# Three hidden-unit buffers and a reordered schedule in a fused attention and two-block MLP kernel

### Which function is being tuned?

```python
def _attn_ref(q, k, v, centroids):
    # q_n, k_n, c_n: rows scaled to length 1
    ...
    q_assign = np.argmax(np.einsum('bhsd,hcd->bhsc', q_n, c_n), axis=-1)
    k_assign = np.argmax(np.einsum('bhsd,hcd->bhsc', k_n, c_n), axis=-1)
    mask = q_assign[:, :, :, None] == k_assign[:, :, None, :]
    scores = np.where(mask, scale * np.matmul(q, k.transpose(0, 1, 3, 2)), -1000000000.0)
    attn = np.exp(scores - np.max(scores, axis=-1, keepdims=True))
    attn = attn / (np.sum(attn, axis=-1, keepdims=True) + 1e-09)
    return np.matmul(attn, v)                  # 2 x 8 heads x 768 x 64

def _moe_ref(x, w1, w2, w3, w_out):            # d_model 512, d_ff 1024
    return (((x @ w1) * (x @ w2)) @ w3) @ w_out

def _moe2_ref(x, w_in, w_out):                 # d_model 512, d_ff 2048
    h = x @ w_in
    return (h * np.clip(h + 3.0, 0.0, 6.0) / 6.0) @ w_out

# out = moe2(moe(attention laid out as 1536 tokens x 512))
```

### What does the change do?

- The split gated units have three buffers (`LEAD = 3`) instead of two; the third pair lies on two `part` buffers, and a wait on `s_gate` guards it.
- In the first block's narrowings the two chunks alternate for `f` = 2 to 5 (chunk by chunk at both ends), the `w_fold` tiles are split once per `f` instead of once per chunk and `f`, and three buffers hold them.
- The sums and splits of the weight block that follows a first-block narrowing are made amid the narrowing instead of in the last wide step; those after the second block's first narrowing are made at other steps of it, as are the mixes (`22 * k` for `28 * k`).
- Two stores at the start of the last pass stand after ScalarE's copies instead of before them.
- In the front, block 6's and 7's loads are issued earlier, GpSimd makes two heads' mask columns before it splits block 7, and ScalarE copies the first logit rows before it splits block 6.

```diff
--- before.py
+++ after.py
@@ -105,6 +105,7 @@
 WIDE_FIRST, OUT_FIRST = (8, 16, 24, 40), {2: 32, 3: 48}
 BLOCKS = 56
 LAST_TWO = F2T - 2
+LEAD = 3
 MIXED = {2: 0, 4: 1, 5: 2, 7: 3}
 MIXES = 16
 
@@ -159,12 +160,17 @@
 def down_order(q):
 
     if q < 2:
-        return [(c, f) for c in range(2) for f in range(F1T)]
+        return ([(c, f) for c in range(2) for f in range(2)] + [(c, f) for f in range(2, F1T - 2) for c in range(2)]
+                + [(c, f) for c in range(2) for f in range(F1T - 2, F1T)])
     return [(c, f) for f in range(LAST_TWO) for c in range(2)] + [(c, f) for c in range(2) for f in range(LAST_TWO, F2T)]
 
 
 def down_step(q, c, f):
     return (2 * F1T * q if q < 2 else 4 * F1T + 2 * F2T * (q - 2)) + down_order(q).index((c, f))
+
+
+def hidden_set(q, c, f):
+    return down_order(q).index((c, f)) % LEAD
 
 
 def banks(g):
@@ -180,7 +186,7 @@
     if q == 0:
         return "attention", SLOTS - 1 - MIXES + k
     if q == 3:
-        return "down", 28 * k // MIXES
+        return "down", 22 * k // MIXES
     return ("wide", k) if k < STEPS else ("down", (k - STEPS) * 15 // STEPS)
 
 
@@ -282,11 +288,13 @@
         parts = [[sb(f"part{k}{i}", [P, HALF], at=part_at[2 * k + i]) for i in range(2)] for k in range(3)]
         g_hi = [sb(f"g_hi{i}", [P, HALF], F32R, at=small_at + half_size * (2 + i)) for i in range(2)]
         g_lo = [sb(f"g_lo{i}", [P, HALF], F32R, at=small_at + half_size * (4 + i)) for i in range(2)]
+        g_hi.append(sb("g_hi2", [P, HALF], F32R, at=part_at[2]))
+        g_lo.append(sb("g_lo2", [P, HALF], F32R, at=part_at[4]))
         gate_at = probs_at + 12 * half_size
         gate = [sb(f"gate{i}", [P, HALF], at=gate_at + half_size * i if i < 24 else w_fold_at + half_size * (i - 24))
                 for i in range(2 * F2T)]
-        f_hi = [sb(f"f_hi{i}", [P, DM], F32R, at=gate_at + 16 * half_size + 4 * DM * i) for i in range(2)]
-        f_lo = [sb(f"f_lo{i}", [P, DM], F32R, at=gate_at + 16 * half_size + 4 * DM * (2 + i)) for i in range(2)]
+        f_hi = [sb(f"f_hi{i}", [P, DM], F32R, at=gate_at + 16 * half_size + 4 * DM * i) for i in range(LEAD)]
+        f_lo = [sb(f"f_lo{i}", [P, DM], F32R, at=gate_at + 16 * half_size + 4 * DM * (LEAD + i)) for i in range(LEAD)]
         assert part_at[1] + half_size <= s_set[0] and s_set[0] + 12 * BLK <= ops_at + 2 * ops_size and small_at + 6 * half_size <= w_fold_at
         assert gate_at + 24 * half_size <= small_at and part_at[3] + half_size <= ops_at + 3 * ops_size - 8 * BLK
         out_at = [mix_at + 4 * DM * i for i in range(3)] + [w_fold_at + 8 * half_size + 4 * DM * i for i in range(2)]
@@ -460,12 +468,12 @@
 
             load(4, w3[4])
             load(5, w3[5])
+            load(6, w3[6])
             load_ops(0)
-            load(6, w3[6])
+            load(7, w3[7])
             load_ops(1)
             load_raw(2)
             load_raw(3)
-            load(7, w3[7])
             load(GATE0, w12[0])
             load(GATE0 + 1, w12[1])
             load_mask(0)
@@ -556,10 +564,10 @@
             split_lo(1, 0)
             split_lo(1, 1)
             block_low(6)
-            block_low(7)
             hot_columns(0)
             scale_q(2)
             hot_columns(1)
+            block_low(7)
             split_hi(2)
             split_lo(2, 0)
             split_lo(2, 1)
@@ -644,10 +652,10 @@
                         mix_part(q, k)
 
             def fold_low(q, c, f):
-                d = down_step(q, c, f)
-                pool.wait_ge(s_fhi, d + 1)
-                nc.gpsimd.tensor_tensor(f_lo[d % 2][:], w_fold[:, f * DM:(f + 1) * DM], f_hi[d % 2][:].bitcast(F32),
-                                        ALU.subtract).then_inc(s_flo, 1)
+                if c == 0 and q < 2:
+                    pool.wait_ge(s_fhi, F1T * q + f + 1)
+                    nc.gpsimd.tensor_tensor(f_lo[f % LEAD][:], w_fold[:, f * DM:(f + 1) * DM], f_hi[f % LEAD][:].bitcast(F32),
+                                            ALU.subtract).then_inc(s_flo, 1)
 
             for s in range(SLOTS):
                 normalise(s)
@@ -667,7 +675,8 @@
             for q in range(4):
                 for f in range(STEPS):
                     n = following(wide_block(STEPS * q + f))
-                    prepare(n)
+                    if f < STEPS - 1 or q >= 2:
+                        prepare(n)
                     if q < 2:
                         if f >= STEPS - 2:
                             fold_low(q, *down_order(q)[f - STEPS + 2])
@@ -675,13 +684,24 @@
                 order = down_order(q)
                 for i, (c, f) in enumerate(order):
                     if q < 2:
-                        if i + 2 < len(order):
-                            fold_low(q, *order[i + 2])
+                        if i + LEAD < len(order):
+                            fold_low(q, *order[i + LEAD])
                         mix_parts(q + 1, "down", i)
+                        n = WIDE_FIRST[q + 1]
+                        if i == 2:
+                            weight_sums(n)
+                            last_weight_sum(n)
+                        if i in (6, 8):
+                            block_low_next(n, i // 8)
                     else:
                         n = following(OUT_FIRST[q] + f // 2)
-                        if c == 0 and f % 2 == 0 and n:
+                        if c == 0 and f % 2 == 0 and n and block_of(n)[0] == "out":
                             prepare(n)
+                        if q == 2 and (c, f) == (0, LAST_TWO - 2):
+                            weight_sums(WIDE_FIRST[3])
+                            last_weight_sum(WIDE_FIRST[3])
+                        if q == 2 and f == LAST_TWO:
+                            block_low_next(WIDE_FIRST[3], c)
                         if q == 2:
                             mix_parts(3, "down", i)
 
@@ -736,9 +756,10 @@
                 wo_high(k)
             act.wait_ge(s_cent_sq, 1)
             nc.scalar.activation(cs[1][:], cs[0][:], ACT.Sqrt).then_inc(s_sqrt, 1)
-            for n in range(2, 7):
+            for n in range(2, 6):
                 block_high(n)
             rows_of_logits(0)
+            block_high(6)
             rows_of_logits(1)
             block_high(7)
             block_high(GATE0)
@@ -823,14 +844,18 @@
                 nc.scalar.activation(gate_tile(g, which)[:], source, ACT.Relu, bias=three[:]).then_inc(s_relu, 1)
 
             def hidden_high(q, c, f):
-                d = down_step(q, c, f)
-                if d >= 2:
-                    act.wait_ge(s_down, d - 1)
-                if q < 2:
-                    nc.scalar.copy(f_hi[d % 2][:], w_fold[:, f * DM:(f + 1) * DM]).then_inc(s_fhi, 1)
+                i = down_order(q).index((c, f))
+                if q < 2 and c == 0:
+                    if f >= LEAD:
+                        act.wait_ge(s_down, down_step(q, 1, f - LEAD) + 1)
+                    nc.scalar.copy(f_hi[f % LEAD][:], w_fold[:, f * DM:(f + 1) * DM]).then_inc(s_fhi, 1)
+                if i >= LEAD:
+                    act.wait_ge(s_down, down_step(q, c, f) + 1 - LEAD)
+                elif i == 2:
+                    act.wait_ge(s_gate, gated(STEPS * q + STEPS - 2, 12))
                 tile, ready = hidden(q, c, f)
                 act.wait_ge(s_gate, ready)
-                nc.scalar.copy(g_hi[d % 2][:], tile[:]).then_inc(s_ghi, 1)
+                nc.scalar.copy(g_hi[i % LEAD][:], tile[:]).then_inc(s_ghi, 1)
 
             def x2_high(q, c, *tiles):
                 act.wait_ge(s_down, down_step(q, c, F1T - 1) + 1)
@@ -862,18 +887,15 @@
                 for f in range(STEPS):
                     g = STEPS * q + f
                     n = following(wide_block(g))
-                    wide = block_of(n)[0] == "wide"
+                    wide = block_of(n)[0] == "wide" and f < STEPS - 1
+                    here = wide or q >= 2
                     if f == 0 and q in (1, 2):
                         x2_high(q - 1, 1, 0, 1)
-                    if f == 0 and q == 3:
-                        store(2, 1, 0)
-                    if g and f:
+                    if f and here:
                         block_high_next(n, 0)
                     copy_out(g, 0)
                     if f == 0 and q in (1, 2):
                         x2_high(q - 1, 1, 2, 3)
-                    if f == 0 and q == 3:
-                        store(2, 1, 1, 2)
                     if g and not f:
                         block_high_next(n, 0)
                     if g == 0:
@@ -886,12 +908,17 @@
                     copy_out(g, 1)
                     if q >= 2:
                         relu(g, 11)
-                    block_high_next(n, 1)
+                    if f == 0 and q == 3:
+                        store(2, 1, 0)
+                    if here:
+                        block_high_next(n, 1)
                     if q >= 2 and f:
                         relu(g - 1, 12)
                     if wide:
                         sums_high(n, True)
```

(54 more changed lines are left out.)

### Where does the old version spend its time?

The page is one execution under the profiler, slowest core; times in us unless marked ns, Lnnn a source line. Parts: engine busy times, 40 slices in busy tenths (PEclk is TensorE's granted clock), DMA queues, the critical chain, the costliest instruction groups (busy, mean ns, idle before and its releaser), DMA issues.

```text
span 765.9 us, 11965 instructions
## 1 busy us (share of the span) xinstructions
PE 730.3 (95%) x4001; PEld 597.9 (78%) x4001; DVE 484.6 (63%) x865; ACT 427.5 (56%) x871; POOL 530.8 (69%) x550
## 2 busy tenths in 40 slices
PE   6878999999999999999989998999999989999997
PEld 5656666666666665999889998899987768998886
DVE  6215767677677677477786776878855454884222
ACT  6115666666667676454455454567754345775333
POOL 4855767677766777997878989788645657862321
PEclk9989999999999999999999999999999999999999
DMA  8545535437347300221001120002211223221212
GB/s 315 133 148 132 131 90 155 116 93 184 89 109 172 69 24 19 66 83 56 29 1 55 59 82 27 1 28 84 82 56 56 70 82 102 79 83 55 69 42 82
DMA packets 34571, 65.29 MB, mean 85 GB/s; under 512 B 5328, under 2 KB 10448, under 8 KB 34512
## 3 DMA queue, kind: packets, MB, share of 16 engines
q1 hardware_dynamic: 32928, 61.66, 28.2%
q10 hardware_dynamic: 1584, 2.88, 1.0%
HBM read 40.93 MB, written 3.15 MB: 58 GB/s over the span
## 4 chain that ended last, share of the span: by engine, by line
PE 67%; POOL 14%; DVE 6%; issue 5%; ACT 4%; DMA 2%; SPq 1%; ACTq 0%; POOLq 0%; DVEq 0%
PE ps L1178 14%; PE ps L1180 13%; PE ps L1179 13%; PE ps L1282 9%; PE ps L1268 7%; PE ps L1256 6%; PE ps L1258 4%; DVE g_lo L1099 3%; POOL sum_raw L583 2%; POOL sum_raw L584 2%; POOL b_lo L496 2%; POOL sum_raw L586 2%; POOL b_lo L571 2%; POOL mix L618 1%; POOL sum_raw L593 1%
## 5 line engine op out<-in xcount | busy, mean ns | idle before, releaser
L571 POOL TENSOR_TENSOR b_lo<-stage,b_hi 128x512 fp32r<-128x512 f32 x94 | 109.7, 1167 | 108.1 <-ACT b_hi L771 107.8
L1099 DVE TENSOR_TENSOR g_lo<-gate,g_hi 128x384 fp32r<-128x384 f32 x96 | 84.6, 881 | 87.2 <-ACT g_hi L833 86.7
L537 POOL TENSOR_SCALAR probs<-probs,recips 128x768 f32<-128x768 f32 x96 | 87.3, 910 | 61.1 <-DVE recips L1005 61.1
L999 DVE TENSOR_REDUCE neg_max<-ps 128x1 f32<-128x768 f32 x96 | 91.4, 952 | 53.8 <-PE ps L1258 53.7
L710 ACT ACTIVATE probs<-ps,neg_max 128x768 f32<-128x768 f32 x96 | 86.6, 902 | 16.2 <-DVE neg_max L999 13.5
L833 ACT CAST g_hi<-gate 128x384 fp32r<-128x384 f32 x96 | 49.3, 513 | 67.1 <-PE ps L1180 66.5
L1282 PE MATMUL ps<-probs_t,v_raw 128*64 128x384 f32 x384 | 82.0, 510 | 0.0
L1178 PE MATMUL ps<-b_hi,g_hi 128*128 128x512 f32 x192 | 76.8, 400 | 4.3 <-DVE g_lo L1099 4.3
L1268 PE MATMUL ps<-ident,probs 128*128 128x128 f32 x576 | 78.8, 272 | 1.1 <-POOL probs L537 1.0
L1179 PE MATMUL ps<-b_lo,g_hi 128*128 128x512 f32 x192 | 76.0, 396 | 0.0
L1180 PE MATMUL ps<-b_hi,g_lo 128*128 128x512 f32 x192 | 75.8, 395 | 0.0
(11 more groups left out here) (118 smaller groups left out, 1890.1 us busy)
## 6 DMA issues: line engine op xcount, KB each, us to landing
stage<-in_wio SPq DMA_DIRECT2D x64, 256.0 KB, 2.6
stage<-in_w SPq DMA_DIRECT2D x48, 256.0 KB, 3.0
qk_ops<-qk_split SPq DMA_DIRECT2D x32, 384.0 KB, 5.0
qk_raw<-in_qk SPq DMA_DIRECT2D x16, 384.0 KB, 5.2
qk_ops<-qk_split SPq DMA_DIRECT2D x32, 192.0 KB, 4.8
v_raw<-in_v SPq DMA_DIRECT2D x16, 192.0 KB, 2.5
out<-out_sb ACTq DMA_DIRECT2D x11, 256.0 KB, 2.0
wo_raw<-in_wo SPq DMA_DIRECT2D x8, 256.0 KB, 5.8
```

The lines of the kernel that those rows point to most:

```text
L537: nc.gpsimd.tensor_scalar(probs[s % PROBS][:], probs[s % PROBS][:], recips[:, s:s + 1], 1.0, ALU.mult, ALU.mult).then_inc(s_norm, 1)
L571: nc.gpsimd.tensor_tensor(b_lo[n % 2][:, cols], stage[n % 2][:, cols], b_hi[n % 2][:, cols].bitcast(F32), ALU.subtract).then_inc(s_lo[half ...
L999: nc.vector.tensor_reduce(neg_max[:, g:g + 1], scores[g % 2], AX.X, ALU.max, negate=True).then_inc(s_max, 1)
L1099: nc.vector.tensor_tensor(g_lo[d % 2][:], hidden(q, c, f)[0][:], g_hi[d % 2][:].bitcast(F32), ALU.subtract).then_inc(s_glo, 1)
```

### How long did it take before?

| | |
|---|---|
| median of three runs | 766.71 us (765.77 to 767.55) |
| profiled execution | 767.65 us, span 765.9 us |
| PE busy | 730.3 us, 95% |
| PEld busy | 597.9 us, 78% |
| POOL busy | 530.8 us, 69% |
| DVE busy | 484.6 us, 63% |
| ACT busy | 427.5 us, 56% |
| mean granted TensorE clock | 0.99 |

### What was predicted before the run?

TensorE, busy 95% of the span, was taken as the bound, so only idle moments and slow clock could be won: 8 + 8.5 + 3 + 2.5 + 3 = 25, less 3, makes 22, so 744.7 us; predicted 744.5, between 739 and 752.

### What happened to the run time?

New time over old: 0.968, so faster.

The changed kernel takes 742.35 us (740.81 to 742.88) against 766.89 us of the kernel before, a ratio of 0.968 (95% interval 0.966 to 0.970): 24.5 us faster. The forecast was 744.5 us, between 739 and 752.

The account below looks back on a forecast made before the run.

Parts of the forecast that it names:

- The front: Before attention: loading a weight block earlier and splitting it after the mask columns removes TensorE's waits and slow clock; 8 us.
- The 1 us that was taken back for the mask rows' DMA: In the front: mask rows must still travel by DMA before the first score, with a shorter fold to hide them; 1 us.
- Waits for g_lo: Narrowings and output stages: a third buffer gives a refill two steps instead of one, saving 8.5 of 10.5 us.
- Restarts and slow clock: Narrowings and output stages: 14 pipe restarts after waits give about 3 us; slow clock after the longest wait, 2.5 us.
- Waits for part: ScalarE's copies to part wait behind the next block's sums and stores, both moved; 3 of 3.6 us counted as gain.
- 3 us back for moved work in a crowded narrowing: In the narrowing: moved sums and splits hit something, and chunk 1 needs its PSUM banks earlier; 3 us lost.
- chunk 1's PSUM banks wanted at the third step: In the narrowing: chunk 1 needs its PSUM banks at the third step instead of the ninth; part of 3 us back.

### Why was the prediction right?

The time fell by 24.5 us because TensorE, which bounds the kernel, waited less in the front, in the narrowings and output stages, and at the ends of wide steps. The main cause is the third buffer for the split gated units. Put on a kernel that had only the front reordered (with three w_fold buffers and two stores moved beside it), it took the time from 759.2 to 745.3 us, some 14 us: 8.2 us of the first block and 5.6 us of the second by the traces. Two pairs of runs differ in the unit buffers alone. Taken out of the finished change, the third one cost 15.7 us (742.4 to 758.0 us); added to a kernel with the alternation and the sums in their old place, it gave 8.2 us (750.7 to 742.5 us). The new front was worth 6.6 us by its own run (4.4 to 8.8). What is left, some 3 to 4 us, is the alternation and the moved sums.

Point by point:

- **The front, forecast as 8 us.** It gave 6.6 us alone; 8.1 us lie there between the traces before and after. The mask columns no longer stand behind the split of a late block, so the wait of 5.7 us is gone, and with it the window at clock 0.53. The 1 us that was taken back for the mask rows' DMA was seen as a wait of 1.1 us. In the trace with the new front alone this wait was 1.7 us, some 3 us at half clock followed, and the front gained only 5.5 us. Attention behind it took 232.7 us before and after and gave nothing back.
- **Waits for g_lo, forecast as 8.5 of 10.5 us.** They fell by 7.4, to 3.1. The mechanism was right: with two buffers a unit's split may start only when the step before last has ended, and the chain of ScalarE's f_hi and g_hi and VectorE's g_lo with other work ahead of it outlasts one step. With a third buffer and the sums in their old place no such wait was left.
- **Restarts and slow clock, forecast as 3 and 2.5 us.** Both were somewhat too small. From first to last matmul the two narrowings went from 40.4 and 40.5 us to 35.6 and 35.7, 9.6 us less, of which the waits that the profile lists are 5.2: so some 4.4 us were restarts and gaps too short to be listed. After the wait of 2.7 us TensorE worked for 6.2 us at half clock, which cost about 3 us, and this stretch vanished. This is the part by which counted waits understate a gain: with the third buffers alone 13.9 us went, though all g_lo waits together were 10.5 us and waits for part rose from 3.6 to 5.1.
- **Waits for part, forecast as 3 of 3.6 us.** They fell by 2.9.
- **3 us back for moved work in a crowded narrowing.** Too much. The forecast left 2 us of g_lo waits and added these 3; the changed kernel has 3.1 us of them in all, and a run with the sums put back had none but 4.4 us more of waits for part, and took 742.5 us, the same within the timing's uncertainty. The suspect named beside them, chunk 1's PSUM banks wanted at the third step, shows in no wait.

The whole sum was 22 us, and the profiled pair differs by 26.8 us and the medians by 24.5. For the passes behind attention the forecast was 14 us (8.5 + 3 + 2.5 + 3 - 3), and the traces show 19.2: 7.4 of g_lo waits, 4.4 of restarts, 3 of slow clock and 2.9 of waits for part account for all but some 1.5 us. So the mechanisms were right, and the sizes partly offset each other: the sum was low by about 2 us of restarts and slow clock and by about 2 us that it took back for the moved work and that no wait shows, and high by 1 us of g_lo waits. That the medians came within 2.5 us of the forecast is in part the luck of such offsets.

What the forecast did not see is how the parts depend on each other. It credited one split of w_fold per tile together with the third buffer. Apart, each is a remedy for the same waits: the buffers alone gave 13.9 us, the alternation alone 8.5 us, both 16.7 us. The move of the sums is no remedy by itself. With the third buffers but a split in every step it made the kernel 8 us slower (745.3 to 753.4 us), as GpSimd's four sums stood before an f_lo in each narrowing, TensorE idled 2.1 us and then ran at half clock. With the alternation but two unit buffers it made it 7 us slower (750.7 to 758.0 us), as the sums stood before a g_hi at the end of an output stage. Only with both is it harmless, and its 1.7 us by the traces lies within the timing's uncertainty.

The chain in the changed kernel at that same place shows why three buffers bear it (start us, us, what):

```profile
600.48 0.83 ACT sum_hi L827
...
601.68 0.52 ACT g_hi L858
...
602.22 0.56 DVE g_lo L1135
602.78 1.21 DVE sum_lo L1101 x2
603.99 2.05 DVE g_lo L1135 x2
...
606.08 0.50 PE ps L1219
```

The work is still a chain of over 5 us, but TensorE held one more finished unit and waited two times 0.9 us in it; the kernel before waited 2.7 us at once.

The granted clock fell to 0.50, the lower of its two levels, at waits: near the end of the one of 2.7 us in the kernel before, and 0.9 us after the one of 2.1 us with the third buffers, the sums moved and w_fold split in every step. It stayed at 1.00 through the changed kernel's two waits of 0.9 us. The Trainium skill, in TensorE: Matmul & The Clock Gate, Part 1, says that this clock is gated by how busy the array has been and that activity releases it. The traces agree in kind: each fall came during or just after a wait, and the clock was back at 1.00 after 3 to 6 us of work. The length of the wait alone does not tell whether it falls, as the last section shows.

The moved stores, present in all runs but the one with the front alone, are worth little: with them and the alternation, which does not touch the second block, that block took 199.4 us against 199.9, and the waits for part were 3.0 us against 3.6. Not settled is how much of the third buffers' 8.2 us in the first block belongs to the third w_fold buffer, which was not taken away by itself.

### What carries over to other kernels?

When a helper engine that works in program order feeds the bounding engine through two buffers, look at what stands before the refill in its queue, not only at the refill's own length: third buffers were worth 14 us here, more than the 10.5 us of waits they removed. Do such a step first, and move work into the freed stage only afterwards, because the same move cost 7 to 8 us while either buffer or queue was still tight. Count matmuls per window beside idle time, since restarts and the clock after a wait do not show as waits.

### What was not expected of the hardware?

One wait of 2.1 us was enough for TensorE's clock to fall to half, and not at once: it worked again for about 1 us at full clock, then some 3 us at 0.50 (0.32 us from start to start of a matmul of 384 columns, where it was 0.17). Two waits of 0.9 us, 3 us apart, did not lower it. But the length of the wait does not settle it. With the new front alone a wait of 1.7 us had the same consequence, 0.9 us at full clock and then 3 us at 0.50. In the run that took the third unit buffer out of the change, TensorE stood idle for 2.3 us just before 597 us and the clock did not fall (us, busy and matmuls, clock, DMA share, GB/s):

```profile
595.00:600.00 5.00, 2.97 (x13) 0.95 0.02 8
```

In the same trace a wait of 2.9 us from 614 us on had some 3 us of work at 0.50 behind it. The cost comes and goes between executions of one kernel, too: with the new front alone the four took 757.2, 758.6, 759.7 and 760.9 us at mean granted clocks of 1.000, 0.998, 0.997 and 0.996.

In the profiled execution of that kernel, the change with two unit buffers, the granted clock was about 0.95 from 15 us to the end, but for the half-rate stretch behind its wait of 2.9 us. From 100 to 290 us it and the changed kernel show:

```profile
100.00:290.00 190.00, 190.00 (x1167) 0.95 0.43 106
```

```profile
100.00:290.00 190.00, 189.64 (x1179) 1.00 0.43 106
```

That is 1% fewer matmuls at a clock 5% lower, and its 759.39 us is only 1 to 2 us over the same kernel's other executions at a clock of 0.993 to 0.995.
